# Decayed linear attention and two feed-forward layers: attention matmuls cut to 64x64 quarters of the TensorE array

### What is the reference?

```python
for t in range(S):
    state = alpha[:, :, t, :, None] * state + np.einsum('bhd,bhe->bhde', k[:, :, t], v[:, :, t])
    y[:, :, t] = np.einsum('bhd,bhde->bhe', q[:, :, t], state)
x = y.transpose(0, 2, 1, 3).reshape(B * S, H * D)
h = x @ w_in;  g = np.maximum(0.01 * h, h);                        x = g @ w_out
h = x @ w_in2; g = np.where(h > 0, h, np.exp(np.minimum(h, 0)) - 1); out = g @ w_out2
```

### What does the change do?

The chunk's two halves of 64 tokens become separate. Scores are computed within each half only, 64x64; the values' part runs over the 64 tokens of a half. The state is carried in two steps a chunk, so that the second half sees the first half's update in `state_in[:, 1]`, without decay between them because of the scaling about the middle. Updates are made per half and per head, without the cross-head blocks. Each matmul takes one 64x64 quarter of the array, given by the operand's partitions (head, or half) and the output's (half, or head); a result's halves lie in two PSUM banks. `attend` reads the state first by those quarters where head and half differ, waits for its own semaphore `crossed`, and goes on with the others. Masks and score copies are half as large; `join_heads` (the block-diagonal decay) is gone; the copy of the result is two ACT copies; the carry is one job step later (slot + 2), and attention of the early jobs at slot + 3. All transposes are made also in the last unit. Job 1 is attended as a whole.

```diff
-                JOB_SLOT[d] = STEPS * (blk - 1) + SPACING * (i - 1)
+                JOB_SLOT[d] = STEPS * (blk - 1) + SPACING * (i - 1) - 1
...
-        ATTEND_AT[JOB_SLOT[d + 1] if near else slot + 2] = d
+        ATTEND_AT[JOB_SLOT[d + 1] if near else slot + 3] = d
     ATTEND_SLOT = {d: slot for slot, d in ATTEND_AT.items()}
+    STATES_AT = {slot + 2: d for slot, d in SLOT_JOB.items()}
...
-        causal = sb("causal", [P, P], I32)
+        causal = sb("causal", [P, HALF], I32)
         ident = sb("ident", [ROWS, ROWS])
-        scores = sb("scores", [P, 2, QK])
+        scores = sb("scores", [P, 2, HQ])
         k_turned = sb("k_turned", [P, GROUPS * ROWS])
-        state_in = sb("state_in", [ROWS, 2, UNIT, 2 * ROW_B])
-        state = sb("state", [ROWS, PAIRS, 2 * DH])
+        state_in = sb("state_in", [ROWS, 2, 2, UNIT, ROW_B])
+        state = sb("state", [ROWS, PAIRS, DH])
...
-            if d == 1:
-                return o_ps[0], o_ps[1], o_ps[2]
-            return s_ps[0], s_ps[1], a_ps
-        def scores_of(d):
-            return scores if d % 2 == 0 else part
+            return (o_ps[0], o_ps[1]) if d == 1 else (s_ps[0], s_ps[1])
+        def turned_bank(d):
+            return o_ps[2] if d == 1 else a_ps
+        def update_banks(d):
+            if d < FIRST_JOBS:
+                return ((h_ps[0], h_ps[1]), (a_ps, o_ps[2]))[d]
+            return banks(d)
+        def updates_of(d, half):
+            return update_banks(d)[half][0:ROWS, HQ:HQ + GROUPS * DH].rearrange("p (u c e) -> p u c e", u=2, c=UNIT)
+        def result_of(d, half):
+            return banks(d)[half][0:ROWS, HQ:2 * HQ].rearrange("p (i t) -> p i t", i=GROUPS)
+        def y_half(d, half):
+            return y_pair[:, d % 2, :].rearrange("p (i h t) -> p i h t", i=GROUPS, h=2)[:, :, half, :]
+        def scores_of(d, head):
+            return (scores if d % 2 == 0 else part)[:, head, 0:HQ]
+        def attends_with_next(d):
+            return d in ATTEND_SLOT and ATTEND_SLOT[d] == JOB_SLOT.get(d + 1)
...
+        def seen_later(d, c, half):
+            return not (last_unit(d) and c == UNIT - 1 and half)
+        def sees_state(d, c, half):
+            return place(d)[1] > 0 or c > 0 or half > 0
...
-            def copy_y(d):
+                nc.scalar.copy(k_turned[:], turned_bank(d)[:, 0:GROUPS * ROWS]).then_inc(turn_copied, 1)
+            def copy_y(d, both=True):
                 act.wait_ge(y_ready, d + 1)
+                if attends_with_next(d):
+                    act.wait_ge(scores_ready, d + 2)
                 wait(act, x_moved[d % 2], 16 * MOVES * (d // 2))
-                nc.scalar.copy(y_pair[:, d % 2, :], banks(d)[2][0:ROWS, 0:QK]).then_inc(y_copied, 1)
+                if both:
+                    nc.scalar.copy(y_half(d, 1), result_of(d, 1))
+                nc.scalar.copy(y_half(d, 0), result_of(d, 0)).then_inc(y_copied, 1)
...
             def mask_scores(d):
                 dve.wait_ge(scores_ready, d + 1)
+                if d >= FIRST_JOBS:
+                    dve.wait_ge(y_copied, d)
                 wait(dve, y_ready, d - 1)
-                allowed = causal[:].unsqueeze(1).to_broadcast([P, GROUPS, P])
+                allowed = causal[:].unsqueeze(1).to_broadcast([P, GROUPS, HALF])
                 for head in range(2):
-                    nc.vector.copy_predicated(scores_of(d)[:, head, :].rearrange("p (g t) -> p g t", g=GROUPS), allowed,
-                                              banks(d)[head][:, 0:QK].rearrange("p (g t) -> p g t", g=GROUPS)
+                    nc.vector.copy_predicated(scores_of(d, head).rearrange("p (g t) -> p g t", g=GROUPS), allowed,
+                                              banks(d)[head][:, 0:HQ].rearrange("p (g t) -> p g t", g=GROUPS)
                                               ).then_inc(scores_masked, 1)
             def carry_state(d):
                 s, u0 = place(d)[1], pairs_of(d)
-                updates = banks(d)[2][0:ROWS, 0:GROUPS * 2 * DH].rearrange("p (u c h e) -> p u c h e", u=2, c=UNIT, h=2)
-                now = state[:, u0:u0 + 2, :].rearrange("p u (h e) -> p u h e", h=2)
-                kept = head_decay[:, d % 2].rearrange("p (u c) h -> p u c h", u=2)
+                now = state[:, u0:u0 + 2, :]
+                kept = chunk_decay[:, d % 2].rearrange("p (u c) -> p u c", u=2)
                 def stepped(instruction):
                     nonlocal steps_done
                     dve.wait_ge(state_steps, steps_done)
-                def seen(c):
-                    return state_in[:, :, c, :].rearrange("p u (h e) -> p u h e", h=2)[:, :, :, 0:DH]
+                def seen(c, half):
+                    return state_in[:, half, :, c, 0:DH]
                 def decayed(c):
-                    return kept[:, :, c, :].unsqueeze(3).to_broadcast([ROWS, 2, 2, DH])
+                    return kept[:, :, c].unsqueeze(2).to_broadcast([ROWS, 2, DH])
                 dve.wait_ge(updates_ready, d + 1)
-                dve.wait_ge(heads_decayed, d + 1)
+                dve.wait_ge(decays_joined, joined_after(d))
                 wait(dve, y_ready, d)
-                if s == 0:
-                    stepped(nc.vector.tensor_tensor(seen(1), updates[:, :, 0], decayed(1), ALU.mult))
-                else:
-                    stepped(nc.vector.tensor_tensor(seen(0), now, decayed(0), ALU.mult))
-                    stepped(nc.vector.tensor_tensor(now, seen(0), updates[:, :, 0], ALU.add))
-                    stepped(nc.vector.tensor_tensor(seen(1), now, decayed(1), ALU.mult))
-                if not last_unit(d):
-                    stepped(nc.vector.tensor_tensor(now, seen(1), updates[:, :, 1], ALU.add))
+                for c in range(UNIT):
+                    if sees_state(d, c, 0):
+                        stepped(nc.vector.tensor_tensor(seen(c, 0), now, decayed(c), ALU.mult))
+                        stepped(nc.vector.tensor_tensor(seen(c, 1), seen(c, 0), updates_of(d, 0)[:, :, c], ALU.add))
+                    else:
+                        stepped(nc.vector.tensor_copy(seen(c, 1), updates_of(d, 0)[:, :, c]))
+                    if seen_later(d, c, 1):
+                        stepped(nc.vector.tensor_tensor(now, seen(c, 1), updates_of(d, 1)[:, :, c], ALU.add))
                 assert steps_done == steps_after(d)
+            def copy_other_half(d):
+                dve.wait_ge(y_ready, d + 1)
+                nc.vector.tensor_copy(y_half(d, 1), result_of(d, 1)).then_inc(other_half_copied, 1)
...
             def score(d):
-                a, qt, kt = banks(d)[2], q_of(d), k_of(d)
+                qt, kt = q_of(d), k_of(d)
                 pe.wait_ge(prepared, prepared_after(d))
-                if d > 1:
+                if d >= FIRST_JOBS:
                     pe.wait_ge(scores_masked, 2 * d)
-                if d == 2:
-                    pe.wait_ge(y_copied, 2)
+                    if not attends_with_next(d - 1):
+                        pe.wait_ge(y_copied, d)
                 for i in range(GROUPS):
-                    cols = slice(i * P, (i + 1) * P)
-                    for head in range(2):
-                        rows = slice(head * ROW_B, head * ROW_B + DH)
-                        last = mm(banks(d)[head][:, cols], kt[rows, cols], qt[rows, cols], start=True, stop=True)
+                    for half in range(2):
+                        cols = slice(i * P + half * HALF, i * P + (half + 1) * HALF)
+                        for head in range(2):
+                            rows = slice(head * ROW_B, head * ROW_B + DH)
+                            last = mm(banks(d)[head][half * HALF:(half + 1) * HALF, i * HALF:(i + 1) * HALF],
+                                      kt[rows, cols], qt[rows, cols], start=True, stop=True)
                 last.then_inc(scores_ready, 1)
-                if d > 1:
-                    pe.wait_ge(y_copied, d)
-                for u, c in turned_groups(d):
-                    i = u * UNIT + c
-                    last = nc.tensor.transpose(a[:, i * ROWS:(i + 1) * ROWS], kt[:, i * P:(i + 1) * P], ident[:])
+                if d >= FIRST_JOBS:
+                    pe.wait_ge(turn_copied, d)
+                for i in range(GROUPS):
+                    last = nc.tensor.transpose(turned_bank(d)[:, i * ROWS:(i + 1) * ROWS], kt[:, i * P:(i + 1) * P],
+                                               ident[:])
                 last.then_inc(turned, 1)
             def update_states(d):
-                a = banks(d)[2]
                 pe.wait_ge(turn_copied, d + 1)
                 pe.wait_ge(v_loaded[d % NB], load_count(d, 1))
-                for u, c in turned_groups(d):
-                    i = u * UNIT + c
-                    cols = slice(i * 2 * DH, (i + 1) * 2 * DH)
-                    last = mm(a[0:ROWS, cols], k_turned[:, i * ROWS:(i + 1) * ROWS], v_t[:, d % NB, cols],
-                              start=True, stop=True)
+                if d == 1:
+                    pe.wait_ge(turn_copied, 1)
```

(158 more changed lines are left out.)

10 lines of the change are left out of this document (1 added, 9 removed).

### Where does the old version spend its time?

The page is one execution under the profiler, slowest core; times in us unless marked ns, Lnnn a source line. Parts: engine busy times, 40 slices in busy tenths (PEclk is TensorE's granted clock), DMA queues, the critical chain, the costliest instruction groups (busy, mean ns, idle before and its releaser), DMA issues.

```text
span 917.4 us, 12938 instructions
## 1 busy us (share of the span) xinstructions
PE 902.8 (98%) x4954; PEld 760.0 (83%) x4954; DVE 504.2 (55%) x885; ACT 293.1 (32%) x535; POOL 65.6 (7%) x65
## 2 busy tenths in 40 slices
PE   8999999999999999999999999999999999999998
PEld 6889998878887888788888888888888888888886
DVE  6888875665655555564222364445445454454443
ACT  2443232223222222322244432322332323322322
POOL 7140000000000000000025420000000000000000
PEclk8999999999999999999999999999999999999999
DMA  7654322212111222310022220100200200200101
GB/s 225 193 161 142 93 72 67 70 48 83 48 48 48 83 55 52 91 39 9 9 73 100 104 69 1 40 30 1 69 1 1 69 0 1 70 1 1 34 1 35
DMA packets 50701, 53.62 MB, mean 58 GB/s; under 512 B 8784, under 2 KB 44368, under 8 KB 50640
## 3 DMA queue, kind: packets, MB, share of 16 engines
q1 hardware_dynamic: 47648, 39.69, 15.6%
q0 software_dynamic: 2304, 12.58, 3.8%
q10 hardware_dynamic: 688, 0.52, 0.2%
HBM read 38.62 MB, written 9.44 MB: 52 GB/s over the span
## 4 chain that ended last, share of the span: by engine, by line
PE 94%; DVE 3%; POOL 1%; issue 1%; DMA 1%; ACT 0%; SPq 0%; DVEq 0%; POOLq 0%
PE h_ps L925 14%; PE h_ps L927 14%; PE h_ps L926 14%; PE o_ps L942 14%; PE o_ps L941 14%; PE o_ps L940 14%; PE s_ps L858 3%; PE a_ps L898 3%; PE a_ps L889 2%; PE a_ps L875 2%; PE a_ps L865 1%; DVE q_k_decay L666 1%; POOL w_lo L463 1%; DMA q_k_decay<-qkd 0%; DVE running L643 0%
## 5 line engine op out<-in xcount | busy, mean ns | idle before, releaser
L775 DVE TENSOR_TENSOR g_lo<-g,g_hi 128x512 fp32r<-128x512 f32 (+1 forms) x208 | 135.0, 649 | 237.0 <-ACT g_hi L561 82.0
L925 PE MATMUL h_ps<-x_hi,w_hi 128*128 128x512 f32 (+1 forms) x624 | 238.0, 381 | 7.4 <-DVE x_lo L755 5.6
L927 PE MATMUL h_ps<-x_hi,w_lo 128*128 128x512 f32 (+1 forms) x624 | 232.8, 373 | 0.0
L942 PE MATMUL o_ps<-g_hi,w_lo 128*128 128x512 f32 (+1 forms) x624 | 232.7, 373 | 0.0
L926 PE MATMUL h_ps<-x_lo,w_hi 128*128 128x512 f32 (+1 forms) x624 | 232.6, 373 | 0.0
L941 PE MATMUL o_ps<-g_lo,w_hi 128*128 128x512 f32 (+1 forms) x624 | 232.6, 373 | 0.0
L940 PE MATMUL o_ps<-g_hi,w_hi 128*128 128x512 f32 (+1 forms) x624 | 232.6, 373 | 0.0
L549 ACT ACTIVATE g<-h_ps 128x512 f32<-128x512 f32 (+1 forms) x112 | 60.1, 537 | 261.1 <-PE h_ps L927 261.1
L925 PEld LDWEIGHTS h_ps<-x_hi,w_hi 128*128 128x128 f32 x624 | 117.4, 188 | 30.2 <-DVE x_lo L755 7.3
L941 PEld LDWEIGHTS o_ps<-g_lo,w_hi 128*128 128x128 f32 x624 | 117.5, 188 | 20.8
L940 PEld LDWEIGHTS o_ps<-g_hi,w_hi 128*128 128x128 f32 x624 | 117.5, 188 | 20.7
(11 more groups left out here) (79 smaller groups left out, 482.3 us busy)
## 6 DMA issues: line engine op xcount, KB each, us to landing
w_raw<-w_layers POOLq DMA_DIRECT2D x16, 768.0 KB, 4.8
q_k_decay<-qkd SPq DMA_DIRECT2D x32, 224.0 KB, 4.1
x_raw<-x_mid SPq DMA_DIRECT2D x6, 768.0 KB, 5.9
x_mid<-y_out SPq DMA_DIRECT2D x5, 768.0 KB, 4.3
q_k_decay<-qkd SPq DMA_DIRECT2D x16, 227.5 KB, 3.2
q_k_decay<-qkd SPq DMA_DIRECT2D x32, 112.0 KB, 2.6
x_raw<-y_pair SPq DMA_DIRECT2D x68, 48.0 KB, 2.0
v_t<-v_pairs SPq DMA_DIRECT2D x16, 192.0 KB, 4.3
```

What stands on the lines that cost most here:

```text
L775: nc.vector.tensor_tensor(g_lo[:, j % G_SLOTS, 0:n], g[:, s, 0:n], g_hi[:, j % G_SLOTS, 0:n].bitcast(F32), ALU.subtract).then_inc(g_lo_rea ...
L925: mm(ps, w_hi[:, m, cols], x_hi[:, blk % 2, k, 0:n], start=(k == 0), stop=False)
L927: last = mm(ps, w_lo[:, m, cols], x_hi[:, blk % 2, k, 0:n], start=False, stop=(k == KT - 1))
L942: last = mm(ps, w_lo[:, m, cols], g_hi[:, s, 0:n], start=False, stop=(m == STEPS - 1))
```

### What were the times without the change?

| | |
|---|---|
| median of 3 runs | 919.87 us (917.97 to 920.75) |
| profiled execution | 919.15 us, span 917.4 us, mean granted clock 0.996 |
| granted clock from 15 to 20 us, and from 20 to 25 us | 0.51, 1.00 |
| PE busy | 902.8 us, 98% of the span, 4954 instructions |
| PE weight loads (PEld) busy | 760.0 us, 83% |
| DVE / ACT / POOL busy | 504.2 us (55%) / 293.1 us (32%) / 65.6 us (7%) |
| chain of waits that ended last | PE 94%, DVE 3%, POOL 1%, issue 1%, DMA 1% |

### Did it help?

New time over old: 0.9866, so faster.

The changed kernel takes 907.98 us (median of 4 runs, 906.72 to 908.66), against 920.31 us for the kernel before in the same comparison (917.97 to 920.91). The ratio is 0.9866 with a 95% interval from 0.9851 to 0.9881, so it is faster by 1.2 to 1.5%.

What follows compares the result with a forecast made beforehand. TensorE was taken to bound the kernel; attention's array time falls from 91 to 89 us and, with 2 to 3 us from the opening, about 5 us less gives 915 us, range 901 to 934.

Steps and rivals of the forecast that it cites:

- What bounds the kernel: Whole kernel: TensorE, busy 98% of the span, pays attention's time in full through its in-order queue; less DVE work does not.
- The price of a quarter's record: Score, value and update matmuls: 22 ns a record including its own weight load, 49 us in all.
- The state's part: Attention's 704 state records: only two quarters work at a time, so no gain; 34 ns each, 24 us, up 5.
- the drain: TensorE's wait on `crossed` in each attention job: drains the array, about 0.25 us a job, 6 us in all.
- The opening: Kernel start at halved clock: the latency chain to the first feed-forward product shortens by some 2 to 3 us.
- The other side: Rival: issue or weight load holds 64-column records to 31 ns, about 935 us; slower by over 0.3% was given 0.35.

### Why the prediction missed the size of the gain

I forecast a gain of 5 us, to 915 us; it was 12.3 us, to 907.98, inside the range of 901 to 934. The direction was right. The 7.3 us between the two gains are what the one-slot shift of the late jobs gives, which I had not priced. My 5 us for all the rest looks right (4.9 measured), but by luck: the quarters gave far more than I took, and the opening lost where I had it gain.

**The main cause.** Two things cut the time. First, moving the late attention jobs one slot earlier removes TensorE's waits for the split of x on DVE: made alone in the old kernel, the shift brought 920.2 us down to 912.9, by 7.3 us, of which 6.0 are waits of TensorE behind the opening. Second, attention matmuls in four quarters run side by side, which cuts TensorE's time behind the opening by 8.7 us; the opening became 4.0 us longer, and 4.9 us are left (912.9 to 908.0). The two profiles agree: behind the opening 5.8 us less of waits, among them the 4.8 us for x_lo from 130 to 520 us, and 8.7 us less of matmuls, less 4.0 us, is 10.5 of the 10.6 us between their spans. The quarters alone are not enough: with the late jobs back at their old slots the new kernel took 921.0 us, no better than the 920.2 us of the old one.

**What bounds the kernel: right in the main.** TensorE's queue in order, 98% busy. After the change it is 99% busy and 96% of the chain of waits. But I also set work on DVE at nothing for the time. Its order counted: all that the shift removed between 130 and 520 us were waits of TensorE for DVE's split of x.

**The price of a quarter's record: mis-sized.** I took 22 ns, between 17 ns for four side by side and 31 ns for two. Values took 15 ns, scores 19 and updates 19 (25 in a batch's last unit). A job's values, scores and updates took 0.48 + 0.62 + 0.61 us, over 24 jobs 41 us, where I had 49: some 8 us of gain that I left out. My surcharge for each record's own weight load had no row behind it. What the trace shows instead is a pace for each quarter: records of one quarter start 56 to 58 ns apart, and the other quarters' fall between them. The old kernel's tiles took a record of 128 columns every 109 ns, two tiles at a time. With the scores ordered one quarter after another, and nothing else changed, the same 32 records of a job took 1.42 us instead of 0.61 and the kernel 925.2 us; side by side is what pays. The Trainium skill, page "TensorEngine Tiling (Array Packing)", section "Theoretical Speedup", gives up to twofold for a dimension of at most 64; here a value record went from 63 ns with 128 columns to 15 ns with 64, which is fourfold for half the columns, so a factor of two from the extra tiles, and the trace agrees. The Trainium skill, page "TensorE: Matmul & The Clock Gate", section "Wait — 56ns, not 53.3ns?", has about 25 ns as the least distance between the starts of back-to-back matmuls; the 15 ns measured between the records of different quarters is below that, and the measurement decides.

**The state's part: right in kind.** I said that it can't gain and loses with the drain, that is, with TensorE's wait for its own semaphore `crossed`: 24 + 6 = 30 us against 19. One full job went from 0.97 to 1.17 us with 32 records instead of 8, about 28 us over 24 jobs. A second wait of the same kind, put into each job, cost 7.55 us or 0.31 us a job (I had 0.25). A state read takes the quarter of its head, whichever half of the chunk it is for, so that only two quarters ever work at once; half and head together choose only the bank and the order about `crossed`. In the first unit of a batch 24 records took about as long as 32 elsewhere: the section from the last matmul before the job to the first after it is 2.92 against 2.95 us. The likely reason is that on each side of `crossed` one of the two quarters still has all its records.

**Jobs that used to skip work: not seen.** A late job of a middle unit, attention and updates together, went from 4.63 to 3.87 us. One of a first unit went from 4.20 to 3.85, and of a last unit from 4.04 to 3.86, as the old kernel left out state reads or transposes and updates there. The new one costs nearly the same in all three. My totals did count the records of each kind, but I did not look at what a record is worth in an uneven quarter.

**The slots: not in my sum at all.** This is the step that failed. I read the shift of the late jobs and the carry's move to slot + 2 in the diff and gave neither a price, though the page before showed 5.6 us of TensorE waiting for x_lo. The shift alone was worth 7.3 us in the old kernel, more than my whole forecast. In the new one it is worth more: the carry of the state, one slot later, stands on DVE ahead of the split of x, and so does a 1.8 us reciprocal. Without the shift that made TensorE wait three times for 3.2 us, 9.5 us in all, against 4.8 us before, and after each wait the granted clock fell: after 3.1 us of idle it was 0.66 in the window from 205 to 210 us, that is, part of it at 1.2 GHz. The kernel took 921.0 us. With the split put ahead of the carry and the reciprocal, the old slots gave 905.9 us and no such wait. So the shift is a repair of a delay that the change makes larger, and it repairs the old kernel's delay as well.

**The opening: wrong in sign.** I forecast 2 to 3 us less, since scores and values have the clock halved there; it became 4.0 us longer. The score records did shrink, but the time was set by the chain behind them. Three things in the profile go with it.

- The state step of job 0 took 3.20 us instead of 0.25, because GpSimd's pass over the weights ran at the same time. Starting that pass after the step made it 0.26 us; part of the delay then fell on job 1's step (1.69 us). Job 0's state reads started 1.5 us later than before, and job 1's attention 2.0 us later.
- The granted clock was 0.50 from 20 to 25 us, where it was 1.00 before. Job 1's attention took 3.0 us instead of 1.9, and 1.7 us in the run with GpSimd's pass moved, at a clock of 0.84. It ended about 23.3 us before and 26.3 us after.
- The first split of x took 1.92 us instead of 0.43, again beside a pass of GpSimd, and DVE came to it only after its reciprocal. From the end of job 1's attention to the third block it is now 6.0 us instead of 5.1.

Before the change job 1 was attended by pairs, its first copy out overlapping the second pair's matmuls. I didn't run the pairs alone; where the split of x took 0.42 us, that last stretch was 5.5 us, so that little more than 0.4 us of the 4.0 can be theirs (an estimate). With the pass moved the median stayed at 907.9 us, so the opening's loss is read from single profiles, and no median shows it won back.

The Trainium skill, page "SBUF — State Buffer", section "SBUF: two separate sides", says that the two engines' shared port pair is an exclusive lock, which a DVE instruction with two SBUF inputs and a GpSimd one that reads SBUF can't hold together. The trace agrees for the state step, which ended when GpSimd's passes did; and the two steps that stretched here both read two operands from SBUF. Before the change, job 0's first state step read an operand from PSUM and took 0.34 us beside the same pass.

**The other side.** The rival of 31 ns a record, 935 us, did not happen; the three kinds took 15 to 19 ns, and 25 ns in the updates of a last unit.

### What carries over to other kernels?

Order small matmuls so that neighbours fall in different quarters of the array: 32 records took 0.61 us so, and 1.42 us quarter by quarter. Price every scheduling edit of a diff as well as its arithmetic, above all what a moved step now stands ahead of on its engine: here one shift of a slot was worth 13 us with the change and 7 us without it, and moving one step ahead on DVE did as well as the shift. Before an elementwise step in an opening moves from PSUM to SBUF operands, see what GpSimd does at that moment.

### What did the runs show of the hardware that I had not expected?

- Four fp32 records of 64 columns in four quarters took 60 ns (values) to 76 ns (scores). One quarter took a record every 56 to 58 ns; a score order of one quarter after another came to 44 ns a record, 176 ns for four.
- TensorE's wait for its own last matmul costs 0.31 us, longer than a record's 0.22 us.
- Idle times of 1.6 us amid layer one left the granted clock at 1.00; those of 3.1, 3.0 and 3.4 us were followed by 0.66, 0.69 and 0.73 over 5 us. In the opening of the old kernel with the shift, where 1.8 us of idle and a pause of 0.4 us stood close together, the two windows from 25 to 35 us have 0.80 and 0.86.
- DVE steps with both operands in SBUF stretched beside GpSimd's passes: one of 0.26 us to 3.20 and 1.69 us, one of 0.43 us to 1.92 us.
